# Gather before scatter in the gpsimd pass of the second experts

**Profiler page.** The page is one execution under the profiler, slowest core; times in us unless marked ns, Lnnn a source line. Parts: engine busy times, 40 slices in busy tenths (PEclk is TensorE's granted clock), DMA queues, the critical chain, the costliest instruction groups (busy, mean ns, idle before and its releaser), DMA issues. The chain is left out here.

```text
span 2302.6 us, 52419 instructions
## 1 busy us (share of the span) xinstructions
PE 2183.6 (95%) x17708; PEld 2066.2 (90%) x17708; DVE 1749.6 (76%) x4606; ACT 893.2 (39%) x2193; POOL 969.6 (42%) x1115
## 2 busy tenths in 40 slices
PE   8973899999999999999999699999999999999999
PEld 8972789898898989889999599999999999999999
DVE  9988786768768677887545577777777788788787
ACT  5541233242423324243333234444444444444444
POOL 7570333334333333333333353645463635436333
PEclk9995899999999999999999899999999999999999
DMA  8887121111212112122121131212121211211111
GB/s 280 293 279 266 28 75 41 60 58 46 70 42 75 37 48 74 42 71 82 38 83 47 46 108 48 74 45 82 43 79 46 80 46 40 84 46 43 46 47 43
DMA packets 86196, 183.03 MB, mean 79 GB/s; under 512 B 14318, under 2 KB 50929, under 8 KB 86066
## 3 DMA queue, kind: packets, MB, share of 16 engines
q0 software_dynamic: 31872, 85.58, 12.0%
q1 hardware_dynamic: 49170, 90.73, 11.8%
q10 hardware_dynamic: 5024, 4.98, 0.6%
HBM read 118.94 MB, written 64.13 MB: 80 GB/s over the span
## 5 line engine op out<-in xcount | busy, mean ns | idle before, releaser
L1970 DVE STREAM_TRANSPOSE m_xT<-above 32x128 f32<-32x128 f32 x1328 | 402.1, 303 | 43.4 <-ACT above L1924 19.0
L1916 ACT ACTIVATE m_hh<-m_hP 128x256 fp32r<-128x256 f32 x664 | 253.9, 384 | 442.0 <-PE m_hP L1871 441.7
L1493 DVE SCALAR_TENSOR_TENSOR m_hl<-m_hP,m_hh 128x512 fp32r<-128x512 f32 (+1 forms) x320 | 218.1, 681 | 258.7 <-ACT m_hh L1182 255.3
L1182 ACT ACTIVATE m_hh<-m_hP 128x512 fp32r<-128x512 f32 (+1 forms) x320 | 189.7, 593 | 579.2 <-PE m_hP L1044 576.9
L895 POOL DMA_INDIRECT y_rows<-spare,m_dest x164 | 179.3, 1093 | 506.3 <-DVE m_dest L1533 400.6
L1981 DVE SCALAR_TENSOR_TENSOR m_hl<-m_hP,m_hh 128x256 fp32r<-128x256 f32 x664 | 281.1, 424 | 143.6 <-ACT m_hh L1916 134.9
L1813 POOL DMA_INDIRECT out_dram<-m_rows,m_dest x166 | 166.5, 1003 | 410.4 <-ACT m_rows L1937 378.9
L885 POOL DMA_INDIRECT spare<-h_rows,m_idx x164 | 183.0, 1116 | 54.8 <-issue 37.5
L1802 POOL DMA_INDIRECT xg<-y_rows,m_idx x166 | 164.3, 990 | 96.3 <-POOL m_idx L1798 69.5
L1882 PE MATMUL m_yP<-w_1h,m_hh 128*128 128x256 f32 x672 | 135.2, 283 | 6.1 <-DVE m_hl L1981 6.1
L1871 PE MATMUL m_hP<-xh,w_0h 128*128 128x256 f32 x656 | 132.2, 283 | 7.0 <-issue 7.0
(11 more groups left out here) (317 smaller groups left out, 5661.9 us busy)
## 6 DMA issues: line engine op xcount, KB each, us to landing
spare<-in_moe_w_dram SPq DMA_DIRECT2D x32, 1024.0 KB, 6.8
f_in<-in_f_logit_dram SPq DMA_DIRECT2D x39, 512.0 KB, 4.8
x_in<-in_x_dram SPq DMA_DIRECT2D x39, 512.0 KB, 4.6
h_rows<-kept SPq DMA_DIRECT2D x16, 512.0 KB, 7.0
h_rows<-spare SPq DMA_DIRECT2D x14, 512.0 KB, 5.4
h_rows<-rows ACTq DMA_DIRECT2D x9, 512.0 KB, 5.9
xg<-y_rows,m_idx POOLq DMA_INDIRECT x166
out_dram<-m_rows,m_dest POOLq DMA_INDIRECT x166
```

The lines of the kernel that those rows point to most:

```text
L1182: act.activation(hh[f % 2][:, tokens(i)], hP[f % 2][:, tokens(i)], ACT.Relu).then_inc(hh_ready, 1)
L1493: dve.scalar_tensor_tensor(out=hl[f % 2][:, tokens(i)], in0=hP[f % 2][:, tokens(i)], scalar=0.0, in1=hh[f % 2][:, tokens(i)].bitcast(F32), ...
L1916: act.activation(hh[f % AHEAD][:], hP[f % AHEAD], ACT.Relu).then_inc(hh_ready, 1)
L1970: t = dve.transpose(tokens_of, rows_of)
```

**Starting point.**

- median of three runs: 2304.35 us (2303.91 to 2305.36)
- profiled execution, time and span: 2304.39 us, span 2302.6 us
- TensorE busy, whole span: 95%
- TensorE busy, 1340 to 2300 us: 940.2 of 960 us, granted clock 1.00
- VectorE, ScalarE, gpsimd busy, same stretch: 758.9, 420.2, 453.4 us
- scatter issue (L1813), gather issue (L1802): 1003 ns, 990 ns on gpsimd, two of each in a pass

**Task.**

```python
def _moe2_ref(x, w_gate, w1, w2):            # x (20224, 256), w1 (8, 256, 1024), w2 (8, 1024, 256)
    logits = x @ w_gate
    expert_idx = np.argmax(logits, axis=1)
    ...                                      # gate_w: the softmax value of the chosen expert
    for e in range(8):
        mask = expert_idx == e
        he = np.maximum(x[mask] @ w1[e], 0.0)
        out[mask] = gate_w[mask, None] * (he @ w2[e])
    return out
```

**Modification.** In the pass, the gather of block i+2 is issued ahead of the scatter of block i-1. Raising `rows_free` stays first, and every wait stays with its own operation.

```diff
                 if first:
                     pool.sem_inc(rows_free, 1)
                 else:
                     hand_rows(i)
+                gather(i + 2)
                 scatter_before(i)
-                gather(i + 2)
```

**Predicted.** The prediction took TensorE to bound this stretch, its waits following late `rows_free`. Delays at splits and beside loads summed to 18 us on 2304.35; it forecast 2321 us, 8 in 10 between 2309 and 2331.

**Outcome.** The edit cost 1.3% of the run time.

| | before | after |
|---|---|---|
| median, fastest to slowest | 2304.13 us (2302.93 to 2305.36) | 2333.78 us (2332.38 to 2339.01) |
| ratio, 95% interval | | 1.0128 (1.0111 to 1.0144) |
| profiled execution, time and span | 2304.39 us, 2302.6 us | 2339.01 us, 2337.3 us |
| TensorE busy | 2183.6 us | 2196.0 us |
| TensorE waiting for the low halves of the second experts | 10.9 us | 33.8 us |

The kernel became 29.65 us slower. The profiled execution of after was the slowest of its four, so sums over its trace explain 34.7 us of span.

A forecast was written before the change was run, and what follows sets the result against it.

The forecast's parts named there:

- Ordinary passes hide the later scatter: In ordinary passes, the scatter should land near 1870, before `hand` starts at 1871.25, so most passes lose nothing.
- The scatter lands some 1.4 us after gpsimd has issued it: In an ordinary pass, issuing ends near 1868.5 and the scatter should land some 1.4 us later, near 1870.
- The split starts 1.3 us later: At the change of experts, the weight split and the `rows_free` behind it come 1.3 us later; TensorE has no slack.
- Beside the load, 1.7 us more in six passes: Beside the weight load, the scatter, issued last, should land as the load ends, near 1815.8: 1.7 us more.
- 15 + 1.7 + 1.3 = 18 us on 2304.35: Five experts pay split and load (3.0 us each), the first only the load (1.7), the last split only its shift (1.3).
- the split's term: At the weight splits, the 1.3 us shift per split, 7.8 us for six of the seven.
- the load's term: In the pass beside the weight load, 1.7 us more in each of six passes, 10.2 us in all.
- the way to the other side: Not slower: load's end sets the scatter's landing, split's 1.3 us vanishes in waits, 2303 us; within 0.2% 0.14, faster 0.06.

**Why the kernel became slower, and where the prediction failed.**

The main cause: where experts change, gpsimd's passes are on the path that sets the end, and there the new order makes the scatter late, whose landing lets ScalarE hand over the next block. While ScalarE waits for that, the halves of the hidden layer that TensorE needs next come late. TensorE's waits for them grew from 10.9 to 33.8 us, and the clock that fell after the longer waits cost the same matmuls of the second experts 8.9 us more in the profiled execution. With the old order put back in only two passes of each expert, the one ahead of the weight split and the one beside the weight load, the kernel took 2306.03 us, 1.0008 (0.9998 to 1.0018) of before.

Point by point:

- *Ordinary passes hide the later scatter.* Right. They repeat every 11.37 us in both traces, and with the new order kept in all of them the loss was gone.
- *The scatter lands some 1.4 us after gpsimd has issued it.* Right: 2.4 us in the median from the start of its issue, which is recorded at 1.0 us. The Trainium skill, "DMA: Bandwidth & Descriptors", section "Anatomy of one DMA — SWDGE (gpsimd) path", gives 2.0 us plus the bytes at 436 GB/s, an estimate of 2.3 us for 128 KB; the trace agrees.
- *The split starts 1.3 us later, and TensorE has no slack there: 7.8 us for six of the seven splits.* The mechanism was right and this term mis-sized. The split started 2.4 us later and TensorE waited about 2.5 us more in six places, 14.9 us in all. I had put the shift of an ordinary pass into the one pass that isn't ordinary: ahead of the split, the next expert's matmuls begin with a pause (0.84 us) and `move_off` comes after two of ScalarE's steps that wait for them. The gather waits for `move_off`; the index copy that opens it started 3.86 us after the start of the `hand`, where it starts 2.75 us after it in an ordinary pass.
- *Beside the load, 1.7 us more in six passes, 10.2 us in all.* Near: 8.0 us in all. The reason I gave, that the scatter lands as the load ends, was a part of it. The load does lengthen the landing from 2.5 to 5.0 us, but with the loads left out of both orders the change still cost 24.1 us. What counts is that the scatter is issued behind a gather in a pass that is already late.
- *No word on TensorE's clock.* The sum put this term at nothing, without a reason. Before, no wait in the second experts was over 1.71 us and the granted clock stayed at 1.00. After, ten waits lasted 2.48 us or more; behind seven of them the mean clock over 6 us was 0.50 to 0.75, a mixture of 2.4 and 1.2 GHz, or the lower one alone. In the profiled execution this cost 8.9 us. In the median run, 29.65 us less 22.9 us of waits would leave about 7 us for it, if its waits are those of the trace; that share was worked out, not measured.
- *15 + 1.7 + 1.3 = 18 us on 2304.35.* That sum gives 2322.35 us, and the forecast says 2321; no reason stands for the difference.

So two terms failed, and together they put the time outside the range of 2309 to 2331 us: the split's term was 7.1 us too small, and the clock was left out. Either fault alone would have stayed inside, near 2327 us: that is 2304.13 plus the 22.9 us of waits, and also 2333.78 less 7.1. That the waits came as near to the 18 us of the sum as 22.9 is in part luck, as the load's term was 2.2 us too large. The chance of 0.80 for slower was well placed; the way to the other side, that the load's end alone sets the landing and the split's shift vanishes, didn't happen: the split's shift was longer than I had put it, and beside the load 1.8 us more were lost.

**What to carry to other kernels.**

When a change shifts one engine's order, work out the ordinary pass and then, with their own start times, the few passes beside a switch of weights: slack of one does not carry over to the other. Take the waits and the clock behind them as separate terms. Here the waits of two such places added up (12.0 and 11.2 us over before when only one was changed, 22.9 us with both), while the low clock cost 8.5 to 9.2 us in all three cases; so the kernel lost 22 us with the new order beside the load alone, 19 us with it at the split alone, and 30 us with both. Where the change makes a matmul engine wait longer than it did anywhere before, put the clock behind the wait into the sum. And compare only the stretch in which the change acts: 3.1 us of the growth of the profiled span lay ahead of it.

**What the runs showed of the hardware.**

- Waits of nearly the same length were followed by different clocks: in the new order, after 2.50 us the matmuls went on at 1.00, after 2.48 us at a mean of 0.75 over 6 us. In the second experts of the kernel before, whose longest wait was 1.71 us, the granted clock stayed at 1.00; with the old order put back in both places, one wait of 2.25 us was followed by a mean of 0.72.
- Two weight transfers of 1024 KB on SyncE's queue doubled the landing time of a gpsimd scatter of 2 x 128 KB in the same pass of the new order, from 2.4 to 2.6 us to 4.6 to 5.5 us. Leaving them out won 0.57% (0.36% to 0.77%) in the old order, 13 us, of which TensorE's waits are 9.2 us (10.9 to 1.7 us).
